# Block attention and gated experts on one core: q and k laid out transposed and split on GpSimd, outputs instead of probabilities divided by the row sums, eight fills a pair

**Profiler page.** The page is one execution under the profiler, slowest core; times in us unless marked ns, Lnnn a source line. Parts: engine busy times, 40 slices in busy tenths (PEclk is TensorE's granted clock), DMA queues, the critical chain, the costliest instruction groups (busy, mean ns, idle before and its releaser), DMA issues.

```text
span 1043.6 us, 16755 instructions
## 1 busy us (share of the span) xinstructions
PE 1013.7 (97%) x5674; PEld 900.7 (86%) x5674; DVE 374.7 (36%) x803; ACT 288.5 (28%) x785; POOL 254.3 (24%) x303
## 2 busy tenths in 40 slices
PE   7999999989999999999999999999999999999998
PEld 5777777778999999999999999999999999999997
DVE  6999999973221122212222122212222122212221
ACT  5888888871111111111111111111111111111110
POOL 4666666678000002700000055000000730000000
PEclk9999999999999999999999999999999999999999
DMA  5332322314000000300000013000000200000000
GB/s 124 72 68 68 68 68 66 95 31 132 1 1 0 0 0 20 121 21 1 0 0 0 0 60 101 0 0 0 0 0 0 80 0 30 30 0 30 30 30 30
DMA packets 84292, 35.96 MB, mean 34 GB/s; under 512 B 61488, under 2 KB 77872, under 8 KB 84272
## 3 DMA queue, kind: packets, MB, share of 16 engines
q1 hardware_dynamic: 84272, 35.70, 12.4%
HBM read 30.97 MB, written 4.72 MB: 34 GB/s over the span
## 4 chain that ended last, share of the span: by engine, by line
PE 78%; DVE 12%; ACT 5%; issue 3%; POOL 1%; SPq 1%; DMA 0%; DVEq 0%; ACTq 0%; POOLq 0%
PE banks L822 38%; PE banks L930 38%; DVE neg_max L549 3%; ACT probs L433 3%; DVE pT_lo L570 3%; DVE sum_eps L559 2%; ACT pT_hi L440 1%; ACT x_moved L448 1%; DVE x_sum L581 1%; PE banks L813 1%; DVE kT_lo L591 1%; DVE qT_lo L588 1%; PE banks L784 1%; DVE inv_sum L565 0%; SPq L257 0%
## 5 line engine op out<-in xcount | busy, mean ns | idle before, releaser
L930 PE MATMUL banks<-w_hi,h 128*128 128x512 f32 x1152 | 389.9, 392 | 0.6 <-DVE h L613 0.6
L613 DVE SCALAR_TENSOR_TENSOR h<-banks,h 128x384 fp32r<-128x384 f32 x192 | 107.0, 557 | 640.6 <-ACT h L478 640.5
L478 ACT ACTIVATE h<-banks 128x384 fp32r<-128x384 f32 x192 | 94.3, 491 | 704.2 <-PE banks L822 704.2
L822 PE MATMUL banks<-x_lo,w_hi 128*128 (+1 forms) x768 | 259.4, 338 | 0.9 <-POOL w_lo L384 0.9
L822 PE MATMUL banks<-x_hi,w_hi 128*128 (+1 forms) x768 | 259.4, 338 | 0.0
L822 PE MATMUL banks<-x_hi,w_lo 128*128 (+1 forms) x768 | 258.3, 336 | 0.0
L930 PEld LDWEIGHTS banks<-w_hi,h 128*128 128x128 f32 x1152 | 216.3, 188 | 41.0 <-DVE h L613 0.9
L930 PE MATMUL banks<-w_lo,h 128*128 128x512 f32 x576 | 227.6, 395 | 0.0
L381 POOL TENSOR_SCALAR w_hi<-w_raw 128x1024 fp32r<-128x1024 f32 x32 | 33.6, 1049 | 503.1 <-PE banks L930 503.1
L822 PEld LDWEIGHTS banks<-x_lo,w_hi 128*128 128x128 f32 x768 | 144.6, 188 | 9.6 <-POOL w_lo L384 1.1
L822 PEld LDWEIGHTS banks<-x_hi,w_lo 128*128 128x128 f32 x768 | 144.4, 188 | 8.3
(11 more groups left out here) (66 smaller groups left out, 700.1 us busy)
## 6 DMA issues: line engine op xcount, KB each, us to landing
w_raw<-w SPq DMA_DIRECT2D x64, 256.0 KB, 2.8
out<-total SPq DMA_DIRECT2D x18, 256.0 KB, 2.0
q_nat<-q SPq DMA_DIRECT2D x32, 128.0 KB, 2.4
k_nat<-k SPq DMA_DIRECT2D x32, 128.0 KB, 2.6
v_nat<-v SPq DMA_DIRECT2D x32, 128.0 KB, 2.4
q_nat<-q SPq DMA_DIRECT2D x32, 16.0 KB, 2.1
k_nat<-k SPq DMA_DIRECT2D x16, 32.0 KB, 2.1
v_nat<-v SPq DMA_DIRECT2D x16, 32.0 KB, 2.3
```

What stands on the lines that cost most here:

```text
L478: nc.scalar.activation(h_hi[g % 2], banks[:, bank, 0:UNIT], ACT.Relu).then_inc(h_hi_ready, 1)
L613: nc.vector.scalar_tensor_tensor(h_lo[g % 2], banks[:, bank, 0:UNIT], 0.0, h_hi[g % 2].bitcast(F32), ALU.max, ALU.subtract).then_inc(h_lo_ ...
L822: last = nc.tensor.matmul(banks[:, bank, 0:UNIT], a[:, g, 0, c * P:(c + 1) * P], b[:, bass.ds(c * N + UNIT * u, UNIT)], start=c == 0 and i ...
L930: last = nc.tensor.matmul(banks[:, t, :], a[g % 2][:, rows], b[:, g, 1, :], start=g == 0 and i == 0, stop=g == GROUPS - 1 and i == 2)
```

**Starting point.**

| What | Value |
|---|---|
| device time, median of 3 | 1045.57 us |
| span of the profiled execution (its own time beside: runs took 1045.49 to 1048.72 us) | 1043.6 us |
| busy: TensorE / VectorE / ScalarE / GpSimd | 1013.7 / 374.7 / 288.5 / 254.3 us |
| granted TensorE clock | 0.9 or more of full speed in every slice of the page |
| a turn (one pair) in steady state, by the chain of waits: x_moved copied at 100.17 and again at 113.95 us | 13.78 us |
| the first steady down product of the experts in the chain of waits | 243.96 us |
| TensorE busy from 260 to 1043 us | 779.60 of 783 us |
| splitting one group of weights on GpSimd (w_hi, w_lo) | 1049 + 2400 ns |

**Task.**

```python
scores = scale * np.matmul(q, k.transpose(0, 1, 3, 2))      # scale = 1 / 8
scores = np.where(block_i >= block_j, scores, -1000000000.0)
scores = scores - np.max(scores, axis=-1, keepdims=True)
attn = np.exp(scores)
attn = attn / (np.sum(attn, axis=-1, keepdims=True) + 1e-09)
x = np.matmul(attn, v)                 # then to 2304 rows of 512 columns
p = domain_probs / (domain_probs.sum(-1, keepdims=True) + 1e-09)
for e in range(4):
    h = np.maximum(x @ w1[e], 0.0)     # 512 -> 1024
    out += p[:, e:e + 1] * (h @ w2[e]) # 1024 -> 512
```

**Change tried.** q, k, v, the gates and the weights are laid out by the host: q and k come transposed (head columns on the partitions, in `q_raw` and `k_raw`), so that TensorE doesn't transpose them. GpSimd scales q and splits q and k into hi and lo (`split_qk`). The probabilities are transposed as they are; the row sums of a whole pair are inverted at once, GpSimd spreads the inverses over 64 columns a head (`spread_inverse`), TensorE transposes that into two banks (`fill_inverse`), and VectorE multiplies the outputs (`scale_output`). A pair's transposed probabilities take 8 fills of a bank, where before they took 10. The weights of a group come in one transfer instead of two. The core of the diff:

```diff
+        FILLS = ((0, (0, 1), 0, 1), (1, (0, 1), 0, 2), (2, (0,), 0, 3), (2, (1,), 0, 3),
+                 (3, (0,), 0, 4), (3, (1,), 0, 4), (FULL, (0,), 0, SPLIT), (FULL, (0,), SPLIT, CHUNKS))
...
+            def split_qk(p, r, m):
+                pool.wait_ge(qk_loaded[r], 32 * (m + 1))
+                if isinstance(p, int) and p == 1:
+                    pool.wait_ge(qk_ready, 1)
+                wait(pool, scores_ready, CHUNKS * (p - 1))
+                pool.sem_inc(pool_waited, 1)
+                nc.gpsimd.tensor_scalar(q_raw[r][:, :], q_raw[r][:, :], SCALE, 1.0, ALU.mult,
+                                        ALU.mult).then_inc(q_scaled, 1)
+                nc.gpsimd.tensor_scalar(k_hi[r][:, :], k_raw[r][:, :], 1.0, 1.0, ALU.mult, ALU.mult).then_inc(qk_hi, 1)
+                pool.wait_ge(q_scaled, p)
+                pool.sem_inc(pool_waited, 1)
+                nc.gpsimd.tensor_scalar(q_hi[r][:, :], q_raw[r][:, :], 1.0, 1.0, ALU.mult, ALU.mult).then_inc(qk_hi, 1)
+                pool.wait_ge(qk_hi, 2 * p)
+                pool.sem_inc(pool_waited, 1)
+                nc.gpsimd.tensor_tensor(k_lo[r][:, :], k_raw[r][:, :], k_hi[r][:, :].bitcast(F32), ALU.subtract)
+                nc.gpsimd.tensor_tensor(q_lo[r][:, :], q_raw[r][:, :], q_hi[r][:, :].bitcast(F32),
+                                        ALU.subtract).then_inc(qk_ready, 1)
...
+            def spread_inverse(p, r):
+                pool.wait_ge(inv_ready, p + 1)
+                wait(pool, inv_filled, p)
+                pool.sem_inc(pool_waited, 1)
+                nc.gpsimd.tensor_scalar(inv_wide[:, :, :, :],
+                                        inv_sum[:, r, 0:FULL, :].unsqueeze(3).to_broadcast([P, FULL, 2, D]), 1.0, 1.0,
+                                        ALU.mult, ALU.mult).then_inc(inv_spread, 1)
...
-            def turn(p, r, m, first=False, last=False):
-                for c in range(CHUNKS):
-                    cols = (c + 1) * P if c < FULL else S
-                    pool.wait_ge(inv_ready, CHUNKS * p + c + 1)
-                    pool.sem_inc(pool_waited, 1)
-                    for h in parts_of(c):
-                        nc.gpsimd.tensor_scalar(probs[c][:, h, 0:cols], probs[c][:, h, 0:cols],
-                                                inv_sum[:, c, h:h + 1], 1.0, ALU.mult, ALU.mult).then_inc(probs_ready, 1)
-                    if c == 0 and not first:
-                        x_lo_of(p - 2, r)
-                    if c == 2 and last:
-                        split_weights(0, 0, 0)
-                if not last:
-                    split_v(p + 1, 1 - r, m + r)
-            split_v(0, 0, 0)
-            turn(0, 0, 0, first=True)
-            turn(1, 1, 0, first=True)
+            def turn(t, r, m, older=True, before=True, after=True):
+                if older:
+                    x_lo_of(t - 2, r)
+                if before:
+                    spread_inverse(t - 1, 1 - r)
+                if after:
+                    split_qk(t + 1, 1 - r, m + r)
+                split_v(t, r, m)
...
+            turn(PAIRS - 1, 1, PAIRS // 2 - 1, after=False)
+            for g in range(GROUPS):
+                if g == EARLY:
+                    spread_inverse(PAIRS - 1, 1)
                 split_weights(0, g, g // RAW)
...
             def x_hi_of(p, r):
-                act.wait_ge(x_added[LAST], p + 1)
+                act.wait_ge(x_scaled, p + 1)
                 nc.scalar.copy(x_hi[:, bass.ds(x_offset(p), S)], x_sum[:, r, :]).then_inc(x_hi_out, 1)
...
-            def turn(t, r, older=True, before=True, now=True, after=True):
-                if after:
-                    prep_hi_of(t + 1, 1 - r, 0)
-                if before:
-                    transposed_hi(t - 1, 3, 0)
+            def turn(t, r, older=True, before=True, now=True):
+                if before:
+                    transposed_hi(t - 1, 4)
                     move_output(0, t - 1)
                 if now:
                     exp(t, r, 0)
                 if before:
-                    transposed_hi(t - 1, 3, 1)
+                    transposed_hi(t - 1, 5)
                 if now:
                     exp(t, r, 1, (0,))
                 if before:
-                    transposed_hi(t - 1, 4, 0)
+                    transposed_hi(t - 1, 6)
                 if now:
                     exp(t, r, 1, (1,))
-                if after:
-                    prep_hi_of(t + 1, 1 - r, 1)
                 if before:
-                    transposed_hi(t - 1, 4, 1)
+                    transposed_hi(t - 1, 7)
                 if not now:
                     hidden_hi(0, 0, True)
                 if older:
                     x_hi_of(t - 2, r)
-                if after:
-                    prep_hi_of(t + 1, 1 - r, 2)
                 if now:
                     exp(t, r, 2)
...
+            def inverse(p, r):
+                dve.wait_ge(exp_done, EXPS * (p + 1))
+                nc.vector.tensor_scalar_add(sum_eps[:, :, :], prob_sum[:, r, :, :], 1e-9).then_inc(eps_added, 1)
+                dve.wait_ge(eps_added, p + 1)
+                wait(dve, inv_filled, p - 1)
+                nc.vector.reciprocal(inv_sum[:, r, :, :], sum_eps[:, :, :]).then_inc(inv_ready, 1)
...
+            def scale_output(p, r):
+                dve.wait_ge(inv_filled, p + 1)
+                dve.wait_ge(x_added[0], 2 * (p + 1))
+                dve.wait_ge(x_added[1], p + 1)
+                dve.wait_ge(x_added[2], p + 1)
+                nc.vector.tensor_tensor(x_sum[:, r, 0:FULL * P], banks[:, INV_BANK[0], 0:FULL * P],
+                                        x_sum[:, r, 0:FULL * P], ALU.mult)
+                for h in range(2):
+                    own = slice(h * D, (h + 1) * D)
+                    at = INV_TAIL + h * TAIL
+                    last = nc.vector.tensor_tensor(x_sum[own, r, FULL * P:S], banks[own, INV_BANK[1], at:at + TAIL],
+                                                   x_sum[own, r, FULL * P:S], ALU.mult)
+                last.then_inc(x_scaled, 1)
...
-            def turn(t, r, before=True, now=True, after=True):
-                if before:
-                    add_eps(t - 1, 4)
+            def turn(t, r, before=True, now=True):
                 if now:
                     row_max(t, r, 0)
                 if before:
-                    inverse(t - 1, 4)
-                if after:
-                    prep_lo_of(t + 1, 1 - r, 0)
-                if before:
-                    transposed_lo(t - 1, 3, 0)
+                    inverse(t - 1, 1 - r)
+                    transposed_lo(t - 1, 4)
                 if now:
                     row_max(t, r, 1)
                 if before:
                     add_output(0, t - 1, 1 - r)
-                    transposed_lo(t - 1, 3, 1)
-                if now:
-                    add_eps(t, 0)
-                if before:
-                    transposed_lo(t - 1, 4, 0)
-                if now:
-                    inverse(t, 0)
+                    transposed_lo(t - 1, 5)
+                    transposed_lo(t - 1, 6)
+                if now:
                     row_max(t, r, 2)
                 if before:
-                    transposed_lo(t - 1, 4, 1)
+                    transposed_lo(t - 1, 7)
                 if not now:
                     hidden_lo(0, 0, FIRST_UP_BANK)
...
                 if before:
                     add_output(1, t - 1, 1 - r)
                     add_output(2, t - 1, 1 - r)
                 if now:
-                    transposed_lo(t, 2, 0)
-                    transposed_lo(t, 2, 1)
+                    transposed_lo(t, 2)
+                    transposed_lo(t, 3)
+                if before:
+                    scale_output(t - 1, 1 - r)
...
                 if (n, h) == (0, 0):
                     pe.wait_ge(v_ready, p + 1)
-                    wait(pe, x_added[2], p)
-                elif n == 1:
-                    wait(pe, x_added[1], p)
-                    pe.wait_ge(prep_drained, prepared(p + 2, 1))
+                    wait(pe, x_scaled, p)
                 elif n == 2:
                     pe.wait_ge(x_added[0], 2 * (p + 1))
-                    pe.wait_ge(prep_drained, prepared(p + 2, 2))
...
+            def fill_inverse(p, r):
+                pe.wait_ge(inv_spread, p + 1)
+                pe.wait_ge(x_added[1], p + 1)
+                pe.wait_ge(x_added[2], p + 1)
+                for c in range(FULL):
+                    nc.tensor.transpose(banks[:, INV_BANK[0], c * P:(c + 1) * P],
+                                        inv_wide[:, c, :, :].rearrange("p h d -> p (h d)"), ident[:, :])
+                nc.tensor.transpose(banks[:, INV_BANK[1], INV_TAIL:BANK],
+                                    inv_sum[:, r, FULL, 0:1].to_broadcast([P, P]), ident[:, :]).then_inc(inv_filled, 1)
...
-            def turn(t, r, m, before=True, now=True, after=True):
-                if before:
-                    transpose_probs(t - 1, 2, 0)
```

(111 more changed lines are left out.)

309 lines of the change are left out of this document (113 added, 196 removed).

**Estimate beforehand.** GpSimd's work (10.0 us) in series with attend, move, x_hi and x_lo (6.1) was taken to bound a turn at about 16.3 us. 1045.6 + 33 over 13 turns - 7 at the ends gave about 1071; predicted 1069 us, range 1051 to 1084.

**After the run.** Run time went up by 4.2%.

The changed kernel takes 1089.68 us (median of 4 runs, 1088.69 to 1091.13) against 1045.53 us before: a ratio of 1.042, 95% interval 1.040 to 1.044. The forecast had the side right (slower) and the size wrong: +44 us, not +24, and outside the range given.

A forecast was written before the change was run, and what follows sets the result against it.

The forecast's parts named there:

- the way round: From v's split over TensorE's attend, ScalarE's move to x_hi, to GpSimd's x_lo: about 1.3, 4.2 and 0.54, sum 6.1 us.
- The side, forecast slower: Whole kernel: slower than before with chance 0.89, within 0.3% 0.04, faster 0.07.
- VectorE's relief: VectorE, per pair in attention: its need falls to 10.5 us where a pair took 13.78; so far a gain of 2.5 us.
- waits counted twice: Whole kernel: some waits may be in the sum twice, so 1069 us was predicted instead of about 1071.
- The rival that a cheap turn of 11 to 11.5 us would follow once GpSimd overlaps: Attention turns: GpSimd's work overlaps the rest, TensorE sets the turn, kernel near 1012 us; chance of faster 0.07.
- The ends: Before and after the 13 turns: earlier start, shorter last turn and longer tail together give 7 of the 33 us back.

**Why the change made the kernel slower, and why the forecast was too small.**

**The main cause.** The splitting of q and k went to GpSimd, into a ring of waits. GpSimd's turn begins with x_lo of two pairs ago (what is left of an output after rounding), which waits for the rounded part, x_hi; ScalarE makes x_hi behind the moves and exponentials of its turn; the moves wait for TensorE's attend; and the attend waits for v's split, the last thing GpSimd does in the turn before. So a turn is GpSimd's work (9.76 us in the trace) plus the way round, in which GpSimd waits (6.4 us at the full TensorE clock, 8.6 at the lower one). Thirteen turns went from 178.2 to 228.5 us, though GpSimd's load a turn rose only from 8.9 to 9.5 us. Moving x_lo alone behind v's split took the kernel from 1089.7 to 1037.7 us; a copy of 0.67 us more a turn on GpSimd, which seemed idle 8 us a turn, cost 11.6 us in all with the ring and 0.2 without it.

One link of the ring comes from the same diff: before, GpSimd split v for the next pair (`split_v(p + 1, ...)`), a turn ahead of its use, and now for the pair at hand (`split_v(t, ...)`). That alone does no harm, since with q and k split elsewhere the kernel took 1045.9 us; whether an earlier split of v would cut the ring as well, with q and k on GpSimd, no run shows.

**The side, forecast slower: right, and for the stated reason.** The forecast said that VectorE's relief (27.2 to 18.6 of 28 us, in turns of different length) would buy nothing, since the order of waits puts GpSimd's whole work in series with the way round. With TensorE at full clock, which 28 additional transposes a turn brought about, a steady turn took 16.16 us, where 16.3 had been forecast: 10.0 of work (measured 9.76) and 6.1 of way round (measured 6.4).

**The failed step: the way round was priced at TensorE's full clock.** The prices came from the kernel before, whose granted clock in the attention was 1.00. A longer turn leaves TensorE idle: in one turn it was busy for 2.4 of the 6 us in which GpSimd made k_lo and q_lo and split v. Then the granted clock fell from 1.00 to 0.50, and the attend, the second scores and the fills of the way round ran at 1.2 GHz; ScalarE waited for them. Nine turns took 17.6 to 18.4 us, and the four at full clock 16.1. Over thirteen turns that is 228.5 - 13 x 16.15 = 18.6 us. Keeping the clock up with the added transposes gave 17.5 us back (1072.2 us). The forecast of 1069 missed by 20.7 us, so this term, which the sum lacked, is nearly all of the miss. The remaining 2 us are those that were taken off the sum of 1071 for waits counted twice: no run shows such waits.

**The rival that a cheap turn of 11 to 11.5 us would follow once GpSimd overlaps: half true.** With the ring cut by making x_lo last on GpSimd the kernel is faster than before, but only by 8 us, at 13.76 us a turn and not 11.5. That price was too low for TensorE alone, which is then busy 12.1 us a turn (24.61 / 28 x 13.76). Of the 8 us, 5 come from the expert stage (794.6 us where it was 799.6), where steps of the second layer run in 2.04 us instead of 2.08, as they do in the changed kernel; that the new places of the weights in memory are the reason was not tried. The new way to divide takes back part of the relief: with the division left out as well, the kernel with x_lo last took 1021.0 us, 16.7 less, at 12.65 us a turn. The transposes of the inverses stand between the addition of the outputs and the next scores, where TensorE waited 1.0 us a turn. Putting scores and a fill ahead of them only changed the wait (1041.5 us). What holds the turn at 13.8 us, with no engine busy for more than about 24.7 of 28 us, looks like a chain of hand-overs over TensorE, ScalarE and VectorE; it is named here in part, and no run settles it.

**The parts.** With q and k split by ScalarE and VectorE, and all else as changed, the kernel took 1045.9 us, against 1045.5 before. The host's layout, eight fills instead of ten and the division of outputs made no difference in sum; the 44 us belong to the place of the split and the order around it.

**The ends, forecast at 7 us back: 6.4 in the traces, by luck.** The forecast had all 7 ahead of the first steady down product. There it was 1.4: 3.5 earlier at the first pair, 2.1 lost in the tail. The other 5.0 came in the expert stage, which had not been considered.

**What to carry to other kernels.**

An engine that waits much isn't an engine with room: before work is moved to it, follow what ends its wait, and if that comes back to its own last instruction, what is given to it comes on top of the turn, as 0.67 us did here. The remedy was an order, not a load: the instruction that waits for the others' late work belongs behind the one that they wait for. And where a change makes turns longer, the price of the TensorE steps is to be taken at both of its clocks, since the waits that come with it may lower it.

**What the runs showed of the hardware.**

The granted clock has a feedback on such a ring: nine of thirteen turns went the way round at the lower level (0.50 to 0.59) and four at the full one (1.00), in one trace of one kernel, without any difference in the work; a turn at full clock could be followed by one at half.

An addition on ten numbers a partition on VectorE, `sum_eps`, took 0.16 us when alone and up to 0.60 when GpSimd subtracted; on two numbers, before the change, up to 1.28 us, and in the turn shown here it ended as x_lo ended. The timeline of the kernel before:

```profile
151.10 1.42 POOL L362 TENSOR_TENSOR x_lo<-x_sum,x_hi 128x576 f32 x1 [0.52 <-ACT x_hi L454]
151.28 1.27 DVE L559 TENSOR_SCALAR sum_eps<-prob_sum 128x2 f32<-128x2 f32 x1
```

The Trainium skill, page "SBUF — State Buffer", section "SBUF: two separate sides", says that VectorE, in a mode that uses two ports or with two inputs in SBUF, shares one pair of ports with GpSimd, under an exclusive lock held for a whole instruction. This row agrees (151.28 + 1.27 = 152.55, and x_lo ends at 152.52); in which mode the addition ran it doesn't show. The contention has hardly a part in the outcome: these waits were about 1.3 us a turn before (20.1 us for 41 additions on two numbers in 140 us, less 0.16 us each) and 0.3 after, on an engine that no longer set the turn.
